# Attention scores in two 64-row halves of the array, unread products at both ends, two gate sums on GpSimd

### What does this kernel compute?

```python
def _attn_ref(q, k, v, i_gate, f_gate, o_gate):
    for t in range(S):                                   # S = 768
        m_new = np.maximum(f_gate[:, :, t] + m, i_gate[:, :, t])
        f_stab = np.exp(f_gate[:, :, t] + m - m_new)
        i_stab = np.exp(i_gate[:, :, t] - m_new)
        m = m_new
        C = f_stab * C + i_stab * einsum('bhd,bhe->bhde', vt, kt)
        n = f_stab * n + i_stab * kt
        h_tilde = einsum('bhde,bhe->bhd', C, qt)
        nq = einsum('bhd,bhd->bh', n, qt)
        y[:, :, t] = sigmoid(o_gate[:, :, t]) * h_tilde / maximum(abs(nq), 1.0)

def reference(**kwargs):
    x = attention output as (1536, 320)
    x = _moe_ref(x, ...)     # router, top 2 of 8 experts, 320 -> 1024 -> 320
    return _moe2_ref(x, ...) # 4 experts, weighted by given probabilities
```

### What was edited?

- `qz` is gone, with its zeroing and its loads (the semaphore thresholds for the loads fall from 80 to 48). The scores of a head come from a product over that head's 64 partitions only, 128 columns wide, so there are 12 products for a pair where there were 6. The two heads' products alternate, in an order that keeps them in different PSUM banks, and the tile `psS` is laid out by head first. The semaphore `s_mid` keeps the second head out of the bank that both share until the first head has left it.
- `unread(n)` multiplies constants into a part of `psD` that nothing reads: 20 products before the first transposes, 3 behind them, 5 in the last pair at the place where other pairs have `decays`.
- GpSimd computes `er = ig - mrow` and `gr = dc + first`, and zeroes `decay_rows` and `carry_rows`, all of which VectorE did.
- ScalarE copies the first pair's values into `v1` earlier, before the exponential of `gr`.

```diff
@@ -156,7 +156,6 @@
...
         qT, kT = ([t[:, n, :] for t in qk] for n in range(2))
-        qz = [sb(f"qz{n}", [P, CH, 2, P], F32, att) for n in range(2)]
         qg = [sb(f"qg{n}", [P, S], F32, att) for n in range(2)]
...
@@ -182,7 +181,7 @@
...
 
-        psS = pb("psS", [P, CH, 2, P], att_ps)
+        psS = pb("psS", [P, 2, CH, P], att_ps)
         psD = pb("psD", [P, 2 * S], att_ps)
...
@@ -298,7 +297,6 @@
...
                     sp.dma_start(qk[par][r, :, :].rearrange("d n s -> d (n s)"), src).then_inc(qk_in[par], 16)
-                    sp.dma_start(qz[par][r, :, h, :], src[:, 0:S].rearrange("d (c t) -> d c t", c=CH)).then_inc(qk_in[par], 16)
 
...
@@ -313,10 +311,9 @@
...
             sp.wait_ge(pads, 1)
-            sp.wait_ge(pads_qz, 1)
             load_transposed(0, 0)
             load_by_position(0, 0)
-            sp.wait_ge(pads, 3)
+            sp.wait_ge(pads, 2)
             load_transposed(1, 1)
...
@@ -395,12 +392,18 @@
...
                 pool.memset(v1[n][:, :, :, D:D1], 1.0)
-            pool.memset(qz[1][:, :, :, :], 0.0).then_inc(pads, 1)
             pool.memset(qk[1][:, :, :], 0.0).then_inc(pads, 1)
+            for tile in (decay_rows, carry_rows):
+                pool.memset(f32(tile[:, :]), 0.0).then_inc(rows_zero, 1)
+            pool.wait_ge(gate_chain, 1)
+            pool.tensor_tensor(er[:, :], ig[:, :], mrow[:, :], ALU.subtract).then_inc(er_ready, 1)
             pool.memset(ident[:, :], 0.0).then_inc(consts, 1)
...
                                pattern=[[-1, P]], channel_multiplier=1).then_inc(consts, 1)
+            pool.wait_ge(decay_ready, 1)
+            pool.tensor_tensor(gr[:, :].rearrange("p (c t) -> p c t", c=CH), dc[:, :].rearrange("p (c t) -> p c t", c=CH),
+                               first[:, :].unsqueeze(2).to_broadcast([BH, CH, P]), ALU.add).then_inc(carry_sum, 1)
             pool.memset(not_before[:, :], -1.0).then_inc(consts, 1)
...
@@ -508,6 +511,8 @@
...
             act.activation(decay_rows[0:BH, :], dc[:, :], ACT.Copy).then_inc(decay_hi, 1)
+            act.wait_ge(qk_in[0], 48)
+            act.activation(v1[0][:, :, :, 0:D], kv[0][:, :, 1, :, :], ACT.Copy).then_inc(v1_done, 1)
             act.wait_ge(carry_sum, 1)
...
@@ -524,10 +529,11 @@
...
                 par = i % 2
-                act.wait_ge(qk_in[par], 80 * (i // 2) + 80)
-                if i >= 2:
-                    act.wait_ge(att_y, i - 1)
-                act.activation(v1[par][:, :, :, 0:D], kv[par][:, :, 1, :, :], ACT.Copy).then_inc(v1_done, 1)
+                if i >= 1:
+                    act.wait_ge(qk_in[par], 48 * (i // 2) + 48)
+                    if i >= 2:
+                        act.wait_ge(att_y, i - 1)
+                    act.activation(v1[par][:, :, :, 0:D], kv[par][:, :, 1, :, :], ACT.Copy).then_inc(v1_done, 1)
                 act.wait_ge(decay_mm, i + 1)
...
@@ -649,9 +655,6 @@
...
 
-            dve.memset(qz[0][:, :, :, :], 0.0).then_inc(pads_qz, 1)
-            for tile in (decay_rows, carry_rows):
-                dve.memset(f32(tile[:, :]), 0.0).then_inc(rows_zero, 1)
             dve.wait_ge(in_gates, 32)
...
@@ -659,12 +662,10 @@
...
             link(dve.memset(dd[:, 0:S:P], 0.0))
-            link(dve.tensor_tensor(er[:, :], ig[:, :], mrow[:, :], ALU.subtract))
             dve.wait_ge(consts, 2)
...
             dve.wait_ge(decay_ready, 1)
-            dve.tensor_tensor(gr[:, :].rearrange("p (c t) -> p c t", c=CH), dc[:, :].rearrange("p (c t) -> p c t", c=CH),
-                              first[:, :].unsqueeze(2).to_broadcast([BH, CH, P]), ALU.add).then_inc(carry_sum, 1)
+            dve.wait_ge(er_ready, 1)
             dve.tensor_tensor(er[:, :], er[:, :], dc[:, :], ALU.subtract).then_inc(acol_ready, 1)
...
@@ -685,7 +686,7 @@
...
             def carried(i, par):
-                dve.wait_ge(qk_in[par], 80 * (i // 2) + 80)
+                dve.wait_ge(qk_in[par], 48 * (i // 2) + 48)
                 dve.wait_ge(carry_mm, i + 1)
...
@@ -695,7 +696,7 @@
...
                 dve.wait_ge(sel_done, 2 * i + h + 1)
-                dve.tensor_tensor(PM[par][:, h], psS[:, :, h, :], E[par][:, h], ALU.mult).then_inc(pm_done, 1)
+                dve.tensor_tensor(PM[par][:, h], psS[:, h], E[par][:, h], ALU.mult).then_inc(pm_done, 1)
 
...
@@ -961,20 +962,39 @@
...
 
+            def unread(n):
+
+                for _ in range(n):
+                    pe.matmul(psD[:, 2 * S - 512:2 * S], pick_wide[:, 0:2, :].rearrange("p n d -> p (n d)"), pick_wide[:, 0:512 // HB, :].rearrange("p n d -> p (n d)"),
+                              start=True, stop=True, skip_group_check=True)
+
+            pe.wait_ge(sel_ready, 2)
+            unread(20)
             pe.wait_ge(consts, 4)
...
             ins.then_inc(acol_mm, 1)
+            unread(3)
 
...
 
-                pe.wait_ge(qk_in[par], 80 * (i // 2) + 80)
+                pe.wait_ge(qk_in[par], 48 * (i // 2) + 48)
                 if i >= 1:
                     pe.wait_ge(pm_done, 2 * i)
+                def score(h, n):
+                    r, t = slice(h * HB, (h + 1) * HB), slice(n * P, (n + 1) * P)
+                    return pe.matmul(psS[:, h, n, :], kT[par][r, t], qT[par][r, t], start=True, stop=True, skip_group_check=True)
+
                 for c in range(CH):
-                    ins = pe.matmul(psS[:, c].rearrange("p h t -> p (h t)"), kT[par][:, c * P:(c + 1) * P],
-                                    qz[par][:, c].rearrange("p h t -> p (h t)"), start=True, stop=True, skip_group_check=True)
+                    n = (c + 4) % CH
+                    ins = score(0, n)
+                    if n == CH - 1:
+                        ins.then_inc(s_mid, 1)
+                    n = (c + 2) % CH
+                    if n == 0:
+                        pe.wait_ge(s_mid, i + 1)
+                    ins = score(1, n)
                 ins.then_inc(s_mm, 1)
...
@@ -995,7 +1015,6 @@
...
 
-            pe.wait_ge(sel_ready, 2)
             pe.wait_ge(decay_lo, 1)
...
@@ -1035,6 +1054,8 @@
...
                     decays(i + 1)
+                else:
+                    unread(5)
                 values(i, 1, par)
...
```

More of the change, by code:

```diff
@@ L122, in build @@
         gate_chain, decay_ready, carry_sum, carry_ready = (sem(n) for n in ("gate_chain", "decay_ready", "carry_sum", "carry_ready"))
-        decay_hi, decay_lo, carry_hi, carry_lo, rows_zero = (sem(n) for n in ("decay_hi", "decay_lo", "carry_hi", "carry_lo", "rows_zero"))
+        er_ready, decay_hi, decay_lo, carry_hi, carry_lo, rows_zero = (sem(n) for n in ("er_ready", "decay_hi", "decay_lo", "carry_hi", "carry_lo", "rows_zero"))
         sel_built, sel_ready, ends_mm, ends_ready = (sem(n) for n in ("sel_built", "sel_ready", "ends_mm", "ends_ready"))
@@ L126, in build @@
         acol_mm, acol_ready = sem("acol_mm"), sem("acol_ready")
-        pads, pads_qz, zeros, ys_clear = sem("pads"), sem("pads_qz"), sem("zeros"), sem("ys_clear")
+        pads, zeros, ys_clear = sem("pads"), sem("zeros"), sem("ys_clear")
         qk_in = [sem(f"qk_in{n}") for n in range(2)]
@@ L131, in build @@
         exp_done, pm_done = sem("exp_done"), sem("pm_done")
-        s_mm, dc_mm, att_y = sem("s_mm"), sem("dc_mm"), sem("att_y")
+        s_mid, s_mm, dc_mm, att_y = sem("s_mid"), sem("s_mm"), sem("dc_mm"), sem("att_y")
         c_chain, c_done, y_chain, y_read, x_done = sem("c_chain"), sem("c_done"), sem("y_chain"), sem("y_read"), sem("x_done")
```

### What does the profiler show before the change?

How to read it: one execution, slowest core, us unless ns; L and a number is a source line. 1 busy time by engine, 2 the same in 40 slices (tenths; PEclk the granted TensorE clock), 3 DMA queues, 4 the chain that set the end, 5 groups by cost and what they waited for, 6 DMA issues and landing times.

```text
span 741.0 us, 11122 instructions
## 1 busy us (share of the span) xinstructions
PE 684.0 (92%) x4064; PEld 612.5 (83%) x4065; DVE 399.3 (54%) x667; ACT 287.0 (39%) x470; POOL 102.0 (14%) x137
## 2 busy tenths in 40 slices
PE   2999967899999999999469999999999999999997
PEld 2888824799889899899458998998898898988886
DVE  7667668656536456455155545545554554454422
ACT  6644530454434454454123324333343342332311
POOL 5343302431020220200140100201200001000000
PEclk9999887999999999999869999999999999999999
DMA  8566693375535455340175333343442333422000
GB/s 206 148 148 155 190 367 96 100 213 165 152 128 164 112 169 171 109 136 17 58 222 168 100 102 118 103 128 110 117 131 82 101 95 124 128 85 73 0 0 35
DMA packets 32566, 93.12 MB, mean 126 GB/s; under 512 B 4848, under 2 KB 14832, under 8 KB 32528
## 3 DMA queue, kind: packets, MB, share of 16 engines
q1 hardware_dynamic: 25040, 76.23, 35.5%
q0 software_dynamic: 3264, 11.15, 5.3%
q10 hardware_dynamic: 4224, 5.24, 1.9%
HBM read 79.49 MB, written 13.11 MB: 125 GB/s over the span
## 4 chain that ended last, share of the span: by engine, by line
PE 88%; DVE 5%; issue 2%; DMA 1%; POOL 1%; ACT 1%; DVEq 0%; ACTq 0%; POOLq 0%
PE pY L1147 12%; PE pY L1149 12%; PE pY L1148 12%; PE pH L1132 9%; PE pH L1133 9%; PE pH L1134 9%; PE pH L1139 5%; PE pH L1137 5%; PE psS L976 3%; PE psYa L1029 3%; PE pT L1109 2%; PE psYa L1042 1%; PE psF L1063 1%; PE pH L1091 1%; PE psD L986 1%
## 5 line engine op out<-in xcount | busy, mean ns | idle before, releaser
L576 ACT ACTIVATE h_hi<-pH 128x512 fp32r<-128x512 f32 x160 | 95.7, 598 | 290.1 <-PE pH L1139 290.1
L848 DVE SCALAR_TENSOR_TENSOR h_lo<-pH,h_hi 128x512 fp32r<-128x512 f32 x160 | 110.5, 691 | 174.1 <-ACT h_hi L576 173.0
L1147 PE MATMUL pY<-w_hi,h_hi 128*128 128x320 f32 x608 | 189.2, 311 | 3.9 <-DVE h_lo L848 3.3
L1149 PE MATMUL pY<-w_hi,h_lo 128*128 128x320 f32 x608 | 187.8, 309 | 0.0
L1148 PE MATMUL pY<-w_lo,h_hi 128*128 128x320 f32 x608 | 187.7, 309 | 0.0
L1132 PE MATMUL pH<-x_hi,w_hi 128*128 128x512 f32 (+2 forms) x324 | 126.9, 392 | 6.1 <-issue 3.6
L1147 PEld LDWEIGHTS pY<-w_hi,h_hi 128*128 128x128 f32 x608 | 114.2, 188 | 13.2 <-issue 6.5
L1133 PE MATMUL pH<-x_lo,w_hi 128*128 128x512 f32 (+2 forms) x324 | 123.7, 382 | 0.0
L1134 PE MATMUL pH<-x_hi,w_lo 128*128 128x512 f32 (+2 forms) x324 | 123.2, 380 | 0.0
L684 DVE TENSOR_TENSOR w_lo<-stage,w_hi 128x1024 fp32r<-128x1024 f32 (+1 forms) x79 | 107.1, 1357 | 25.5 <-ACT w_hi L522 25.4
L1148 PEld LDWEIGHTS pY<-w_lo,h_hi 128*128 128x128 f32 x608 | 114.2, 188 | 4.1
(11 more groups left out here) (222 smaller groups left out, 631.5 us busy)
## 6 DMA issues: line engine op xcount, KB each, us to landing
stage<-in_w SPq DMA_DIRECT2D x40, 640.0 KB, 3.9
stage<-in_w SPq DMA_DIRECT2D x40, 512.0 KB, 3.7
stage<-in_w SPq DMA_DIRECT2D x40, 256.0 KB, 3.9
results_by_slot<-acc ACTq DMA_DIRECT2D x8, 640.0 KB, 3.5
qk<-in_qk_t SPq DMA_DIRECT2D x16, 240.0 KB
kv<-in_kv_n SPq DMA_DIRECT2D x8, 480.0 KB
results_by_slot<-acc SPq DMA_DIRECT2D x6, 640.0 KB, 9.4
og<-in_o_n SPq DMA_DIRECT2D x2, 960.0 KB, 9.4
```

Source lines behind the costliest of these rows:

```text
L576: act.activation(HH[s % 2][:, :], pH[s % 2][:, :], ACT.Relu).then_inc(hh_done[layer], 1)
L848: dve.scalar_tensor_tensor(out=HL[s % 2][:, :], in0=pH[s % 2][:, :], scalar=0.0, in1=f32(HH[s % 2][:, :]), op0=ALU.max, op1=ALU.subtract). ...
L1147: pe.matmul(y[:, 0:XD], hh, wh, start=(f == 0), stop=False)
L1149: return pe.matmul(y[:, 0:XD], hl, wh, start=False, stop=(f == NF - 1))
```

### What were the times without the change?

| what | value |
| --- | --- |
| time, median of 3 runs | 743.37 us (742.91 to 745.15) |
| profiled execution | 742.91 us, span 741.0 us |
| TensorE busy, whole span | 684.0 us (92%) |
| VectorE, ScalarE, GpSimd busy | 399.3, 287.0, 102.0 us |
| 0 to 16 us: TensorE, VectorE, ScalarE, GpSimd busy | 2.66, 13.73, 10.05, 8.53 us |
| 32 to 50 us: the same | 17.84, 12.93, 9.13, 6.62 us |
| 100 to 120 us (routing): the same | 9.01, 17.78, 4.21, 0.00 us |

### What did the forecast say?

TensorE was taken to set the pace through attention, with VectorE bounding the pairs after the change. Gains of 3.5 (seven pairs), 3.5 (start) and 0.4 us (end) sum to 7.4: 743.4 to 736.0 us, range 731.5 to 740.5.

### Faster or slower?

Change in run time: -0.41%.

The changed kernel took 741.55 us (median of 19 runs, 740.72 to 745.17) against 743.39 us for the kernel before (19 runs). The two medians differ by 1.84 us (0.25%). The measured ratio of the two, which compares fast runs with fast runs and is not the quotient of these medians, is 0.9959 with a 95% interval of 0.9944 to 0.9975: 0.41% faster, about 3 us, where 7.4 us had been forecast.

What follows compares the result with a forecast made beforehand.

Steps and rivals of the forecast that it cites:

- the warm array of the start: Start of attention: unread products warm the array, so the first scores no longer run at half the rate (4.88 against 2.63 us).
- Halves side by side: Scores in the loop: two 64-row halves run together, a group takes 1.4 us instead of 2.63; 0.5 us per pair, 3.5 us.
- The start: Before the first pair's value products: they begin near 19.2 us instead of 22.7, a gain of 3.5 us.
- the shorter gate chain: Start, on VectorE: two sums of 0.94 us leave its gate chain, and decay products can begin about 2 us earlier.
- The end: Last pair: five unread products cost some 0.9 us, last state products take about half of 2.41 us; 0.4 us net.
- All on the path, since routing waits for attention: Whole kernel: the full 7.4 us saved in attention shortens the total, 743.4 to 736.0 us.

### Why the prediction fell short

**The main cause is TensorE's clock in the first pair.** The forecast was 736.0 us, 7.4 less than before; measured was 741.55 us, by the ratio 0.41% less than before, about 3 us. The step that failed is the first of the seven pairs of heads: the forecast counted 0.5 us of gain in each of the seven, and the first lost 3.8 us. In the changed kernel the granted clock is 0.50 to 0.53 from 20 to 30 us, and the first pair takes 12.26 us where the later ones take 7.80 and where it took 8.50 before the change. With five more unread products in the gap ahead of it the clock stayed at 1.00, the first pair took 7.80 us and the kernel reached the end of the router 4.1 us earlier, 8.25 us ahead of the kernel before and so by more than the 7.4 of the forecast. That kernel took 739.19 us where the kernel before took 744.8 (ratio 0.9941, 0.9913 to 0.9969), and its profiled execution was 2.6 us shorter than that of the changed kernel; in the whole time the difference from the changed kernel (0.9944 to 0.9975) isn't clear of the noise.

The forecast counted the warm array of the start as won for good. It didn't ask what TensorE would do once it had finished its faster work and waited for ScalarE's exponentials, with 0.6 and 0.5 us of idle time in two stretches of 2 us and products of 6 and 41 columns between. Whether the idle time or the short products made the clock fall isn't separated by a run. In the kernel before, at 84 to 86 us, and in a kernel with nothing but the halves and ten unread products behind attention, at 20 to 22 us, it fell behind products of mostly 6 and 41 columns with TensorE busy 1.81 to 1.92 of each 2 us, which points at the short products. The Trainium skill, "TensorE: Matmul & The Clock Gate", section "What's actually happening", says that the throttled state is the default and that activity releases it; the traces agree in part, with 0.50 behind the thin stretch and 1.00 where it was filled; but without the 23 unread products of the start, TensorE ran at half the rate through 17 us of unbroken work.

In the two profiled executions the change gained 2.3 us, 5.1 less than forecast. Of these the first pair makes 4.3 (3.8 lost instead of 0.5 gained), the expert layers 1.9 and the start 0.7; the six other pairs gave 1.0 more than forecast, the end of attention and the router 0.8 more.

**Halves side by side: right.** The step took a scores group from 2.63 to 1.4 us and saw VectorE as the next bound, 0.5 us for each of seven pairs. Measured: 1.54 us a group, and pairs of 7.80 instead of 8.46 us, 0.66 each. The bit more is in part that VectorE's wait was 0.54 to 0.61 us in the pairs behind the one that the forecast was read from (0.53 us); a row of the timeline of the kernel before:

```profile
38.55 0.96 DVE L698 TENSOR_TENSOR PM<-psS,E 128x768 f32<-128x768 f32 x1 [0.61 <-PE psS L976]
```

The wait is gone, and TensorE now waits 0.30 us for VectorE's product in a pair. The Trainium skill, "TensorEngine Tiling (Array Packing)", section "Key Properties", says that different tiles can load weights and multiply in parallel; the trace agrees, with 24 passes of 128 columns in 1.54 us where 12 of 256 had taken 2.63. Of the seven pairs six showed it; the first lost 3.8 us to the clock. With the halves alone, and no unread products, the kernel took 745.77 us, not distinguishable from before (ratio 1.0010, 0.9985 to 1.0035). In its profiled execution every group of products ran at half the rate until about 32 us, where the kernel before had warmed up by 20. That the halves warm the array less isn't shown by this: in another kernel, the halves alone with ten unread products behind attention and so with the same start, the array was warm at 17.7 us and the clock then fell at about 21. Either way the first pair took over 12 us (12.58 and 12.33).

**The start: 3.5 us forecast, 2.8 measured.** The warm array was right, the shorter gate chain was not. The forecast had the decay products begin about 2 us earlier; they began at 13.88 instead of 14.13 us. What was won came behind them, from the warm array: the decay products took 0.97 instead of 1.62 us and the first scores 1.61 instead of 4.88, so that the exponentials on ScalarE and the work of GpSimd behind them set the first value products, at 19.87 instead of 22.69 us. The sums on GpSimd took 2.24 and 2.22 us, against an estimate of 1.9, and two VectorE instructions that began beside them took 1.68 us (0.33 before) and 2.11 us (0.95 before), 2.5 us lost for the two sums of 0.94 us (1.9 in all) that were taken away. With both sums back on VectorE the kernel took 741.61 us, the same as with them on GpSimd (741.55; ratios to before 0.9957 and 0.9959). The Trainium skill, "GPSIMD Engine Reference", section "Key points", says that GpSimd shares its SBUF interfaces with VectorE and contends with VectorE instructions in a 2-port mode or with two SBUF inputs; both held instructions ended at 8.80 and 13.82 us, the first with GpSimd's sum (8.77) and the second 0.8 us behind the other (13.00), which agrees. A third, with two SBUF inputs, began 0.05 us ahead of the second sum and took 0.94 us as before, so here it was the later of two that was held. The unread products of the start are what carries this term: without them the router was done 3.0 us later in the profiled execution.

**The end: 0.4 us forecast, 0.5 measured.** From the first values of the last pair to its last state product the kernel took 5.17 us (78.88 to 84.05), before 5.64 (81.94 to 87.58). The five unread products took 1.23 us, where 0.9 had been taken, and the last state products 1.32 instead of 2.41. The warm array gave another 0.5 us that the forecast hadn't named: six transposes of the router took 0.88 instead of 1.40 us.

**"All on the path, since routing waits for attention": wrong behind the router.** The router passed the lead on whole, 4.2 us at the first gather of rows. The two expert layers gave 1.9 us of it back (618.2 instead of 616.3 us), and 3.4 us with the gap filled (619.7). Where these 1.9 us go isn't settled. Up to the end of the first layer TensorE waited for VectorE's `h_lo` more often in the changed kernel than before; these are the rows of the waits from 110 or 120 to 362 us, before and then after (who waited for what: us in total, times, longest):

```profile
PE pY L1147 <- DVE h_lo L848: 1.1, 3, 0.7
```

```profile
PE pY L1168 <- DVE h_lo L849: 3.2, 5, 1.0
```

That is 2.1 us more of waits; how much of it is on the path isn't shown. Delaying the router by 21 unread products put the end off by 13.4 us for 4.5 us of delay, with a standstill of 4.22 us; in the halves alone, with ten unread products there, a standstill of 2.60 us was not seen again. So what the layers give back hangs on small changes ahead of them. What decides it, the moment at which the layers begin or the length of TensorE's program, stays open. The three long standstills seen (2.60, 2.63 and 4.22 us) ended 2.7 to 3.1 us behind a packet of the DMA queue that the profile names "instruction", which fits a wait of TensorE for its own instructions; no run tests that.

### What carries over to other kernels?

Where work on TensorE is made shorter, look at what it waits for next: a stretch with short products and small gaps can cost the clock for longer than the work that was saved. A few products that nobody reads, placed in that stretch, can win it back (4.1 us at the end of the router here for five). One profile of a kernel may not show how its array starts: two executions of the same start went different ways here, so compare the granted clock and the times of all runs before one of them is explained. Measure a lead again at each stage behind it, and don't move a sum to GpSimd beside VectorE's own chain without counting what it holds up there.

### What was not expected of the hardware?

- Unbroken work did not warm the array in the profiled executions of two kernels: with 64-row scores and mostly products of 6 to 128 columns, TensorE was busy 8.00 of 8 us and ran at half the rate for 17 us (16 to about 33, without unread products at the start). Another execution, with the same start as one of the two, was warm at 17.7 us. In the trace of before, with full-height scores, the rate doubled by the end of their first group of 4.88 us.
- The granted clock read 1.00 in those cold stretches at the start (0 to 33 us without unread products at the start); there only the durations tell: 2.93 against 1.61 us in the timeline for one and the same group of scores.
- A VectorE copy of 16x6 elements that began inside a GpSimd sum took 1.68 us instead of 0.33; a GpSimd mask of 128x128 that began inside a VectorE scan took 1.70 instead of 0.29.
- The expert layers took from 616.3 to 627.1 us with unchanged code of their own, with standstills of 2.60 to 4.22 us that the chain of waits puts down to nothing and that end 2.7 to 3.1 us behind a packet on the instruction queue of the DMA.
